# Four raw weight buffers in place of eight, and the second-layer pieces of the next expert split one tile later

## The diff under test

The four raw buffers over `x_all` are gone; piece c now lands in buffer c % 4. A load of piece c in attention waits for piece c - 4 to be split, and so do all loads of the stages. In the tile that begins an expert, pieces 0 to 3 of the next are split (`now`); pieces 4 to 7 are split in the tile after it (`before`, which reads the table `next_e` one entry back). The waits of ScalarE for `y_half` and `y_done` ahead of pieces 4 to 7 are gone. In the first tile of a stage, pieces 0 and 1 of expert 1 are split early and 2 and 3 late in the tile, and 4 to 7 in the next tile.

```diff
         raw = [sb(f"raw{i}", [P, PC])[:, :] for i in range(HERE)]
-        raw += [x_all[:, i * PC // D:(i + 1) * PC // D, :].rearrange("p t d -> p (t d)") for i in range(8 - HERE)]
...
-            def load_raw(s, e, c, to):
+            def load_raw(s, e, c):
 
                 src = w1[s] if c < 4 else w2[s]
                 src = src[ds(e, 1), :, (c % 4) * PC:(c % 4 + 1) * PC].rearrange("e p n -> p (e n)")
-                sp.dma_start(raw[to], src).then_inc(raw_in[to], 16)
+                sp.dma_start(raw[c % HERE], src).then_inc(raw_in[c], 16)
 
             load_qkv(0, 0)
             sp.dma_start(emb_s[:, 0, :], emb).then_inc(emb_in, 16)
...
                 sp.dma_start(wg[:, :, i * E:(i + 1) * E], g.rearrange("(k p) e -> p k e", p=P)).then_inc(misc_in, 16)
             sp.dma_start(noise_s[:, :, :], noise).then_inc(misc_in, 16)
             for c in range(HERE):
-                load_raw(0, 0, c, c)
+                load_raw(0, 0, c)
             def store_x(t):
                 sp.wait_ge(x_kept, t + 1)
                 sp.dma_start(x_d[rows_of(t), :], x_all[:, t, :]).then_inc(x_stored, 16)
...
             sp.dma_start(x_d[0:1, :], zeros[0:1, :]).then_inc(rows_cleared, 16)
             sp.dma_start(x2_d[0:1, :], zeros[0:1, :]).then_inc(rows_cleared, 16)
             sp.dma_start(gates_d[0:E, :].rearrange("(a e) o -> a (e o)", a=1), zeros[0:1, 0:E]).then_inc(rows_cleared, 16)
+            def load_first(c):
+                sp.wait_ge(first_split, c - HERE + 1)
+                load_raw(0, c // 8, c % 8)
+
             for t in range(4, TT):
                 sp.wait_ge(upd_done, t - 3)
                 load_qkv(t % 4, t)
                 if t >= 6:
                     store_x(t - 6)
-            sp.wait_ge(x_stored, 16 * (TT - 6))
-            sp.wait_ge(x_sq, TT - 6)
-            for c in range(HERE, 7):
-                load_raw(0, 0, c, c)
+                if t in (7, 9, 11):
+                    load_first(t // 2 + 1)
             for t in range(TT - 6, TT - 4):
                 store_x(t)
-            sp.wait_ge(x_stored, 16 * (TT - 4))
-            sp.wait_ge(x_sq, TT - 4)
-            load_raw(0, 0, 7, 7)
-            for c in range(HERE):
-                sp.wait_ge(first_split, c + 1)
-                load_raw(0, 1, c, c)
-            for t in range(TT - 4, TT):
+            load_first(7)
+            for t in range(TT - 4, TT - 2):
                 store_x(t)
-
-            def load_expert(s, e):
-                for c in range(8):
-                    sp.wait_ge(piece_split, e * 8 + (8 * E * s + c - 7))
-                    load_raw(s, e, c, c)
-
-            for c in range(HERE, 8):
-                sp.wait_ge(first_split, c + 1)
-                load_raw(0, 1, c, c)
+            load_first(8)
+            for t in range(TT - 2, TT):
+                store_x(t)
+            for c in range(9, 12):
+                load_first(c)
+
+            def load_expert(s, e, pieces):
+                for c in pieces:
+                    sp.wait_ge(piece_split, e * 8 + (8 * E * s + c - HERE + 1))
+                    load_raw(s, e, c)
+
             sp.dma_start(out.rearrange("(p r) d -> p r d", p=P),
                          zeros[:, :].unsqueeze(1).to_broadcast([P, TT, D])).then_inc(zeroed, 16)
+            load_expert(0, 1, range(HERE, 8))
             with sp.Fori(2, E) as e:
-                load_expert(0, e)
-            load_expert(1, 0)
-            sp.wait_ge(piece_split, 8 * (E + 1))
-            for c in range(HERE):
-                load_raw(1, 1, c, c)
+                load_expert(0, e, range(8))
+            load_expert(1, 0, range(8))
+            load_expert(1, 1, range(HERE))
             sp.wait_ge(x2_stored, 1)
             for t in range(TT):
                 sp.dma_start(x_all[:, t, :], x2_d[rows_of(t), :]).then_inc(got[t], 16)
-            sp.wait_ge(x2_turned, TT)
-            for c in range(HERE, 8):
-                load_raw(1, 1, c, c)
+            load_expert(1, 1, range(HERE, 8))
             with sp.Fori(2, E) as e:
-                load_expert(1, e)
+                load_expert(1, e, range(8))
 
         @block.gpsimd
         def _(pool):
...
             for b in range(2):
                 nc.gpsimd.memset(state[b][:, :, :], 0.0).then_inc(state_cleared, 1)
             nc.gpsimd.memset(zeros[:, :], 0.0).then_inc(zeros_made, 1)
+            for s in range(2):
+                nc.gpsimd.memset(next_e[s][:, 0:1], 1)
             for s, k in enumerate(TOPK):
                 nc.gpsimd.memset(scan_on[s][:, :, 1:], 1.0)
                 nc.gpsimd.memset(scan_on[s][:, :, 0:1], 0.0).then_inc(scans_made, 1)
...
                     keep_x(2 * m + b)
                 for c in PIECES[m]:
                     act.wait_ge(raw_in[c], 16)
-                    nc.scalar.copy(first_piece(c)[0], raw[c]).then_inc(first_rounded, 1)
+                    nc.scalar.copy(first_piece(c)[0], raw[c % HERE]).then_inc(first_rounded, 1)
             act.wait_ge(x_sq, TT)
             nc.scalar.activation(norm[:, 0, :], ssq[:, :], ACT.Sqrt).then_inc(rooted, 1)
             for c in LATE:
                 act.wait_ge(raw_in[c], 16)
-                nc.scalar.copy(first_piece(c)[0], raw[c]).then_inc(first_rounded, 1)
+                nc.scalar.copy(first_piece(c)[0], raw[c % HERE]).then_inc(first_rounded, 1)
             act.sem_inc(rounded, 8)
             act.wait_ge(gate_in, 1)
             nc.scalar.activation(shifted[:, :, :], shifted[:, :, :], ACT.Exp).then_inc(gate_exp, 1)
...
 
                 act.wait_ge(raw_in[c], v * 16 + 16 * (E * s + 1))
                 hi = Wf[:, ds((v % 2) * (4 * WN) + (c // 4 * 2 * WN + c % 4 * PC), PC)]
-                nc.scalar.copy(hi, raw[c]).then_inc(rounded, 1)
-
-            def split_second(s, pieces):
-                for c in pieces:
+                nc.scalar.copy(hi, raw[c % HERE]).then_inc(rounded, 1)
+
+            def first_tile(s):
+                for c in range(2):
                     round_piece(s, 1, c)
-
-            def first_tile(s):
                 relu(s, 0, 0)
+                round_piece(s, 1, 2)
                 x_split_hi(s, 1)
                 relu(s, 1, 0)
                 h_split_hi(s, 0, 0)
                 h_split_hi(s, 1, 0)
-                split_second(s, range(4, 8))
-
-            def tile(s, g, split):
-
-                split((0, 1))
+                round_piece(s, 1, 3)
+
+            def tile(s, g, now, before):
+
+                now((0, 1))
+                before((4, 5))
                 relu(s, 0, g)
-                split((2, 3))
+                now((2, 3))
+                before((6, 7))
                 h_split_hi(s, 0, g)
                 relu(s, 1, g)
                 x_split_hi(s, g + 1)
-                split((4, 5), y_half[s])
                 h_split_hi(s, 1, g)
-                split((6, 7), y_done[s])
+
+            def follows(s, g):
+                return act.value_load(next_e[s][0:1, ds(g, 1)], min_val=0, max_val=E)
 
             def stage(s):
-                if s == 0:
-                    split_second(s, range(0, 4))
                 x_split_hi(s, 0)
                 last_tile = load_last_tile(act, s)
                 if s == 1:
                     store_gates()
-                    split_second(s, range(0, 4))
                 first_tile(s)
                 with act.Fori(1, last_tile + 1) as g:
-                    v = act.value_load(next_e[s][0:1, ds(g, 1)], min_val=0, max_val=E)
-
-                    def split_if(pieces, used=None):
+                    v, w = follows(s, g), follows(s, g - 1)
+
+                    def now(pieces):
                         with act.If(v > 0):
-                            if used is not None:
-                                act.wait_ge(used, g)
                             for c in pieces:
                                 round_piece(s, v, c)
 
-                    tile(s, g, split_if)
+                    def before(pieces):
+                        with act.If(w > 0):
+                            for c in pieces:
+                                round_piece(s, w, c)
+
+                    tile(s, g, now, before)
+                if s == 0:
+                    w = follows(s, last_tile)
+                    with act.If(w > 0):
+                        for c in range(4, 8):
+                            round_piece(s, w, c)
 
             def store_gates():
 
...
 
                 hi, lo = first_piece(c)
                 dve.wait_ge(first_rounded, c + 1)
-                nc.vector.tensor_tensor(out=lo, in0=raw[c], in1=hi, op=ALU.subtract).then_inc(first_split, 1)
+                nc.vector.tensor_tensor(out=lo, in0=raw[c % HERE], in1=hi, op=ALU.subtract).then_inc(first_split, 1)
 
             dve.wait_ge(qpow_made, 2)
             dve.wait_ge(state_cleared, 2)
...
 
                 dve.wait_ge(rounded, v * 8 + (8 * E * s + c + 1))
                 at = (v % 2) * (4 * WN) + (c // 4 * 2 * WN + c % 4 * PC)
```

(41 more changed lines are left out.)

## The computation

```python
def _moe_ref(x, expert_emb, tau, w1, w2):
    ...
    expert_idx = np.argmax(logits, axis=1)
    ...
    for e in range(E):
        mask = expert_idx == e
        ...
        h = np.maximum(x[mask] @ w1[e], 0.0)
        out[mask] = gate_w[mask, None] * (h @ w2[e])

def _moe2_ref(x, w_gate, w_noise, noise, w1, w2):
    ...
    top2 = np.argpartition(-noisy_logits, 2, axis=1)[:, :2]
    ...
    for e in range(E):
        for k in range(2):
            mask = top2[:, k] == e
            ...
            h = np.maximum(x[mask] @ w1[e], 0.0)
            out[mask] += top2_w[mask, k, None] * (h @ w2[e])
```

## The kernel as it stood

| | |
|---|---|
| median of the runs | 721.77 us |
| span of the profiled execution | 719.0 us |
| TensorE matmul busy | 650.1 us (90%) |
| VectorE busy | 351.0 us (49%) |
| ScalarE busy | 296.0 us (41%) |
| GpSimd busy | 197.2 us (27%) |
| DMA | 118.44 MB, mean 165 GB/s |
| raw pieces split in the two stages | 120, 1046 to 1054 ns to round, 1218 to 1221 ns to subtract |
| attention | to about 75 us |
| stage 0 | about 97 to 303 us |
| stage 1 | about 351 to 719 us |

### Its profile

How to read it: one execution, slowest core, us unless ns; L and a number is a source line. 1 busy time by engine, 2 the same in 40 slices (tenths; PEclk the granted TensorE clock), 3 DMA queues, 4 the chain that set the end, 5 groups by cost and what they waited for, 6 DMA issues and landing times.

```text
span 719.0 us, 13666 instructions
## 1 busy us (share of the span) xinstructions
PE 650.1 (90%) x3733; PEld 532.0 (74%) x3734; DVE 351.0 (49%) x623; ACT 296.0 (41%) x443; POOL 197.2 (27%) x291
## 2 busy tenths in 40 slices
PE   2999379999999999872899999999999999999994
PEld 2888248888888888551588878888887887888883
DVE  3888675565566656118632626236244444522211
ACT  2345625464556456062522626235244444422220
POOL 2000021222122222100332434444443534433332
PEclk9999689999999999985999999999999999999998
DMA  6977768755675561452541545517236272211110
GB/s 189 377 268 244 263 203 341 260 171 203 214 240 183 189 232 46 157 184 79 175 165 59 182 153 176 185 59 245 93 96 231 91 250 75 67 62 59 44 58 19
DMA packets 40003, 118.44 MB, mean 165 GB/s; under 512 B 9533, under 2 KB 10557, under 8 KB 38413
## 3 DMA queue, kind: packets, MB, share of 16 engines
q1 hardware_dynamic: 27222, 89.51, 36.5%
q0 software_dynamic: 10608, 28.08, 11.5%
q10 hardware_dynamic: 2154, 0.60, 0.4%
HBM read 103.40 MB, written 18.43 MB: 169 GB/s over the span
## 4 chain that ended last, share of the span: by engine, by line
PE 74%; DMA 11%; DVE 5%; issue 5%; ACT 2%; POOL 2%; POOLq 0%; SPq 0%; DVEq 0%; ACTq 0%
PE bank L778 10%; PE bank L780 10%; PE bank L758 10%; PE bank L779 10%; PE bank L760 9%; PE bank L759 9%; DMA acc<-out_dram,picked_target 6%; PE bank L767 4%; PE bank L749 3%; DMA out_dram<-yrow,picked_target 2%; PE bank L652 2%; PE bank L645 2%; PE bank L632 2%; PE bank L846 1%; DVE yrow L1087 1%
## 5 line engine op out<-in xcount | busy, mean ns | idle before, releaser
L758 PE MATMUL bank<-W,xTh 128*128 (+1 forms) x360 | 148.9, 414 | 5.1 <-DVE xTl L1071 2.8
L778 PE MATMUL bank<-W,hTh 128*128 x360 | 141.0, 392 | 3.1 <-DVE yrow L1087 2.2
L760 PE MATMUL bank<-W,xTl 128*128 (+1 forms) x360 | 141.0, 392 | 0.0
L759 PE MATMUL bank<-W,xTh 128*128 (+1 forms) x360 | 140.5, 390 | 0.0
L780 PE MATMUL bank<-W,hTl 128*128 x360 | 140.4, 390 | 0.0
L779 PE MATMUL bank<-W,hTh 128*128 x360 | 140.1, 389 | 0.0
L528 ACT ACTIVATE hrow<-bank 128x512 f32<-128x512 f32 x90 | 53.7, 597 | 151.8 <-PE bank L760 151.8
L532 ACT CAST hTh<-bank 128x512 fp32r<-128x512 f32 x90 | 52.9, 587 | 147.2 <-PE bank L767 103.5
L1077 DVE TENSOR_TENSOR hTl<-bank,hTh 128x512 fp32r<-128x512 f32 x90 | 62.0, 689 | 91.7 <-ACT hTh L532 86.4
L1071 DVE TENSOR_TENSOR xTl<-bank,xTh 128x512 fp32r<-128x512 f32 x47 | 32.5, 692 | 122.6 <-ACT xTh L524 119.6
L778 PEld LDWEIGHTS bank<-W,hTh 128*128 128x128 f32 x360 | 67.6, 188 | 20.0 <-issue 6.2
(11 more groups left out here) (162 smaller groups left out, 642.7 us busy)
## 6 DMA issues: line engine op xcount, KB each, us to landing
raw<-moe_w_dram SPq DMA_DIRECT2D x64, 512.0 KB, 6.7
x_all<-moe_w_dram SPq DMA_DIRECT2D x64, 512.0 KB
qkv<-att_in_dram SPq DMA_DIRECT2D x12, 1024.0 KB, 7.7
x_d<-x_all SPq DMA_DIRECT2D x12, 256.0 KB, 8.1
out_dram<-zeros SPq DMA_DIRECT2D x1, 3072.0 KB, 13.5
x_all<-x_d SPq DMA_DIRECT2D x12, 256.0 KB, 5.4
xrow<-x_d,picked_ids POOLq DMA_INDIRECT x45, 3.6
gate_row<-gates_d,picked_gate POOLq DMA_INDIRECT x29
```

Of the source, the lines that this page charges most:

```text
L758: pe.matmul(h_ps[half][:, :], xTh[:, k, :], hi, start=(k == 0), stop=False)
L759: pe.matmul(h_ps[half][:, :], xTh[:, k, :], lo, start=False, stop=False)
L760: last = pe.matmul(h_ps[half][:, :], xTl[:, k, :], hi, start=False, stop=(k == KD - 1))
L778: pe.matmul(y_ps[:, :], hTh[:, k, :], hi, start=(k == 0), stop=False)
```

## A guess before measuring

The prediction took TensorE to set the pace in both expert stages. From 721.8 us it took 1 us of gain and added 2 and 1 us for the starts of stages 0 and 1: near 723.5 us, range 717 to 730.

## Measured

Slower: a run takes 2.2% more time than it did.

The changed kernel takes 735.77 us (median of four runs, 734.13 to 744.65) against 719.90 us before (the median of four runs, one more than the three named ahead): 1.0218 times the time, with a 95% interval of 1.0183 to 1.0253. The profiled execution spans 735.2 us against 719.0 us.

What follows compares the result with a forecast made beforehand.

Steps and rivals of the forecast that it cites:

- within 1% of the old: Whole kernel: a time within 1% of the old, chance 0.79; faster by over 1% 0.07, slower by over 1% 0.14.
- TensorE sets the pace and loses no work: Both expert stages: TensorE busy 181.85 of 182.00 us and 340.63 of 343.00 us; the change takes no work from it.
- In the steady state each buffer's loop closes in a tile: Running stages: loading, rounding and subtracting a piece take about 9 us, within a tile of 12.26 us.
- The start of stage 0 is tight: First tiles of stage 0: x of tile 2 ready about 120.1 us against 119.0, costing 1 to 3 us.
- The late pieces named, 6 and 7: Start of stage 0: piece 7's load lands near 116.5 us without queueing, its rounding ends near 117.6.
- The start of stage 1 costs perhaps 1 us: First tiles of stage 1: the tighter buffer loop adds perhaps 1 us.
- Little can be gained: Start of each tile: at most part of TensorE's 5.1 us of idle time ahead of line 758, say 1 us.
- less bunched loads may shorten the fetch of acc: Strongest opposite case: a shorter acc fetch, no yrow and x waits, less attention queueing; about 716 us.
- The four extra pieces fit in ScalarE's and VectorE's idle time: Tile after an expert's first: 4.2 us more on ScalarE and 4.6 us on VectorE fit in idle time.

## Afterwards

### Why the prediction was wrong

The forecast was 723.5 us, within 717 to 730, and most likely a kernel within 1% of the old. The changed kernel took 735.8 us, 1.022 times the time of the old. Two causes make up the loss, in about equal parts.

**Main cause in stage 1: the loads that follow the later split meet the fetch of the output rows.** Each tile there fetches rows of the output, adds its result (`yrow`) and stores them, and the next fetch waits for the store; this ring must close within a tile. `yrow` can come 1.7 us late in a tile of 12.26 us before TensorE waits. With only the order of the splits changed, all eight buffers kept, the kernel took 727.3 us against 718.8 (ratio 1.0138), and TensorE waited 7.7 us for the result row instead of 2.2. With the changed kernel's stage 1 loads cut to a quarter of their bytes, which leaves out part of the weights, every `yrow` came 12.3 us after the last and the stage fell from 354.1 to 342.3 us. With the second half split, and so the same loads issued, at the end of the tile instead of its start it took 343.7 us (350.9 without this edit). The second fetch of one expert grew from 4.64 to 6.81 us. In the profiled executions stage 1 took 8.8 us longer than before the change. Five kernels with the old order and full loads (two of them in all but expert 1's pieces) had it at 342.9 to 345.3 us, three with the new order at 350.9 to 354.1, whether with four buffers or eight; why the changed kernel is 3 us above the other two of the three was not tested.

So the order of the splits is shown as the cause, and that it takes the weight traffic to make the loss. How the loss divides is open. The later split also puts VectorE's subtractions beside a one-column copy of GpSimd that stands in the ring: it took 1.20 us in place of 0.2 in five or six tiles of each of the three slow kernels, in none of the five with the old order and full loads, and in none with the quarter loads, where `yrow` was on time and the copy ran ahead of the subtractions. In the one slow tile that can be compared, the short copy had the fetch issued 0.9 us earlier. No run removes the copy and keeps the loads.

**Main cause in stage 0: a 3 MB zero fill in front of a load that had become urgent.** With four buffers piece 4 of expert 1 cannot be loaded before piece 0 is split, in the first tile; its load went out at 101.0 us, 0.8 us behind the fill, and took 14.4 us. That held the relu of tile 1 and so TensorE, 4.3 us by the wait and, by estimate, 2.5 us more by the clock at 0.50 after it. With the fill moved behind the pieces of the next expert the start of the stage, from the low half of x of its first tile to that of its third, took 21.6 us in place of 28.3 (21.5 before the change), and the kernel 727.0 us in place of 735.8, or 1.0109 times the old in place of 1.0218. With the fill put ahead again in a faster kernel with four buffers, the start went from 21.1 to 27.6 us. The 6.8 us are those of one execution; another with the same stage 0 code took 25.45 us.

Step by step:

- *TensorE sets the pace and loses no work.* Right for stage 0 past its start (busy 173.81 of 174.00 us). In stage 1 the ring set the pace in two tiles of most experts, and TensorE was idle for 9.0 us of 351, before 2.4 of 343.
- *In the steady state each buffer's loop closes in a tile: 6.7 us of load, 1.05 of rounding, 1.16 of subtracting.* Right. With four buffers and the old order stage 1 took 342.9 us, and behind its first tiles stage 0 kept to 12.27 us a tile in every run.
- *The start of stage 0 is tight, 1 to 3 us, "with no queueing".* This is the first step that failed. The place and the engine were right: ScalarE, in order, behind a late piece. The late pieces named, 6 and 7, cost next to nothing once the fill was moved (21.63 us against 21.51). The piece that cost was 4, and the reason was the queue that the prediction set aside. The fill stands in the diff, one line above the loads.
- *The start of stage 1 costs perhaps 1 us.* It measured 1.6 us: there was a wait of 1.1 us on the relu, and 4 us at clock 0.69 behind it.
- *Little can be gained, and less bunched loads may shorten the fetch of acc.* This is the second step that failed, in sign. The loads were not less bunched; they were four and four before as well, 12 us apart. With the order alone changed the second four moved 1.3 us later against `yrow`, the fetch behind them was issued 3.2 us after the first of them in place of 5.7, and it took 6.9 us in place of 4.6. The prediction counted TensorE's waits before as a bound on the gain and never asked how close the ring of store and fetch was to becoming the bound.
- *The four extra pieces fit in ScalarE's and VectorE's idle time.* Right as to the engines, and beside the point: what counts is when their ends release loads.

The terms of the forecast, 721.8 - 1 + 2 + 1, add up to 723.8, not 723.5; that changes nothing. The start of stage 0 was sized at 2 us and measured 6.8; the run of the stages was sized at a gain of 1 us, and stage 1 measured a loss of 8.8. These two misses, 4.8 and 9.8 us, make up the 14.2 us between the change forecast (+1.7 on 721.8) and the one measured (+15.9 on 719.9), within the 2 to 3 us by which stretches that the diff doesn't touch vary from run to run.

### What to carry to other kernels

When a change moves the moment at which a buffer comes free, list the transfers that this moment issues, and lay them over the transfers that some chain waits for, and the work that moves with them over the instructions of that chain. Here equal bytes, with four loads 1.3 us later against that chain, went with a stage 1 that was 5.8 us longer. When buffers are fewer, look at what else stands in the same queue ahead of the first load, because a bulk transfer that cost little with a tile of lead (0.27% here) cost about 1.1% with none. Here the better kernel keeps the four buffers, splits an expert's eight pieces in one tile, lets only expert 1's second half wait for tile 1, and issues the fill once the loads lead by an expert: 715.7 us, 0.65% under the kernel before, of which the place of the fill may be two fifths.

### What the runs showed of the hardware that was not expected

- A wait of 4.3 us inside a stage that was otherwise dense was followed by a granted clock of 0.66 and then 0.50 over 8 us, and the stretch took 6.8 us longer. Shorter idle times had no single outcome: between 104 and 108 us TensorE was idle for 1.7 us with the late fill and for 2.4 us before the change, and the windows up to 120 us read 1.00; with the order alone changed it was idle for 2.1 us there, and the next window read 0.66.
- One-column copies of GpSimd took 1.19 us in place of 0.20 us where VectorE was subtracting pieces (at 416.75 us after the change). The Trainium skill (SBUF — State Buffer, "SBUF: two separate sides") says that a VectorE instruction with two SBUF inputs and a GpSimd instruction that reads SBUF exclude each other for a whole instruction; the trace agrees, 1.19 us being about one subtraction of 1.22. The copy stands in the ring of stage 1 and may carry a part of its loss, as said above.
- How long a fetch of 256 KB of scattered rows took went with how far it stood behind the issue of four weight loads of 512 KB: 7.52 us when issued 1.9 us after the first of them (before the change), 6.92 us at 3.2 us (with the order alone changed), 4.64 us at 5.7 us (before the change).
